# A fused convolution and two feed-forward layers in fp32r: up tiles that rotate past a spare PSUM pair, up beginnings two tiles ahead, and whole down products at three ends

### Which function is being tuned?

```python
w = exp(weight_gen - max(weight_gen, -1)); w = w / (sum(w, -1) + 1e-09)
out = einsum('bshk,bskhg->bshg', w, x_unfolded)      # 7 taps, causal, B=2, S=4096, D=192

g = x @ w_gate                                       # 192 x 1536
x1 = (g * (1.0 / (1.0 + exp(-g))) * (x @ w_val)) @ w_out    # 1536 x 192

h = x1 @ w_in                                        # 192 x 2048
out = (h * clip(h + 3.0, 0.0, 6.0) / 6.0) @ w2_out   # 2048 x 192
```

### What does the change do?

- Where ups stand alone, three PSUM pairs rotate rather than two with one exception: in periods 0 and 1 gated step 2 uses the free `acc_pair` as before, and steps 3 and 4 use the pairs of steps 0 and 1; in period 16 plain step 2 now uses `acc_pair[1]`, and all later ones are turned by one. Steps 3 and 4 wait for the tiles of the step three before, not two.
- The beginning of a step stands two steps ahead of its rest (`ups_ahead`), and `gated_opening` and `plain_opening` no longer make their own beginning.
- At the ends of periods 0, 15 and 16 the last up step no longer begins any down in halves: `finish_downs` is gone, and `down_alone` takes five downs (period 0) or six (15 and 16) whole.
- Each weight piece that ScalarE prepares (`weight_hi`) in period 0 and later stands one turn later, the first of them moving from before period 0 into it, and one operation of the next block's convolution moves from before period 0 into it, behind tile 7.

```diff
--- before.py
+++ after.py
@@ -104,8 +104,8 @@
     dn_piece = {(y, c): place_of("down", y, c) + 1 for y, chunks in ((1, C1), (2, C2)) for c in range(chunks)}
 
 
-    turns = [(0, n) for n in range(PIECES1 + STAGES - OWN)] + [(1, n) for n in range(LAG, N1)]
-    splits_at = {turn: q for q, turn in zip(range(OWN, PIECES), turns)}
+    turns = [(0, n) for n in range(PIECES1 + STAGES - OWN + 1)] + [(1, n) for n in range(LAG, N1)]
+    splits_at = {turn: q for q, turn in zip(range(OWN - 1, PIECES), turns)}
 
 
     BUFFERS = STAGES + 3
@@ -195,10 +195,24 @@
         def softmax_in(i):
             return isinstance(i, int) and i in (1, 2)
 
-        def free_pair(i, n):
-            if n == 2 and isinstance(i, int) and i < 2:
-                return acc_pair[i + 1]
+        def gated_pair(i, n):
+            if isinstance(i, int) and i < 2:
+                if n == 2:
+                    return acc_pair[i + 1]
+                if (i == 0) == (n > 2):
+                    return up_pair[(n + 1) % 2]
             return up_pair[n % 2]
+
+        def plain_pair(i, j):
+            if isinstance(i, int) and i == BLOCKS:
+                if j == 2:
+                    return acc_pair[1]
+                if j > 2:
+                    return up_pair[(j + 1) % 2]
+            return up_pair[j % 2]
+
+        def plain_bank(i, n):
+            return plain_pair(i, (n - N1) // 2)[:, n % 2, :]
 
 
 
@@ -508,9 +522,9 @@
                 wait(act, s_hid_lo, g - 1)
                 act.wait_ge(s_first, g + 1)
                 if n < N1:
-                    nc.scalar.activation(buf, free_pair(i, n)[:, 0, :], ACT.Silu).then_inc(s_bent, 1)
+                    nc.scalar.activation(buf, gated_pair(i, n)[:, 0, :], ACT.Silu).then_inc(s_bent, 1)
                 else:
-                    nc.scalar.activation(buf, up_bank[n % 4][:, :], ACT.Relu, bias=half_col[:, 0:1],
+                    nc.scalar.activation(buf, plain_bank(i, n), ACT.Relu, bias=half_col[:, 0:1],
                                          scale=1.0 / 6.0).then_inc(s_bent, 1)
 
             def round_hi(i, n):
@@ -605,7 +619,6 @@
             act.wait_ge(s_shifted, 2)
             exponentials(TAPS, EARLY * TAPS)
             nc.scalar.activation(warm[:, 1:2], half_col[:, :], ACT.Silu)
-            weight_hi(OWN - 1)
             periods(act, period)
 
             rows = out_rows[:, :].rearrange("p (t d) -> p t d", t=STEPS)
@@ -792,10 +805,10 @@
                 dve.wait_ge(s_bent, g + 1)
                 if n < N1:
                     dve.wait_ge(s_val, i * N1 + n + 1)
-                    nc.vector.tensor_tensor(buf, buf, free_pair(i, n)[:, 1, :], ALU.mult).then_inc(s_hidden, 1)
+                    nc.vector.tensor_tensor(buf, buf, gated_pair(i, n)[:, 1, :], ALU.mult).then_inc(s_hidden, 1)
                 else:
 
-                    nc.vector.scalar_tensor_tensor(out=buf, in0=buf, scalar=1.0, in1=up_bank[n % 4][:, :],
+                    nc.vector.scalar_tensor_tensor(out=buf, in0=buf, scalar=1.0, in1=plain_bank(i, n),
                                                    op0=ALU.min, op1=ALU.mult).then_inc(s_hidden, 1)
 
             def tile_lo(i, n):
@@ -853,7 +866,7 @@
             in2_gaps = [(N1 - 2, 0), (N1 - 2, 1)]
             conv_gaps = [(n, slot) for n in range(N1) for slot in range(2) if (n, slot) not in out_gaps + in2_gaps]
 
-            conv1_gaps = sorted([(n, 1) for n in range(N1 - 1)] + [(9, 0)])
+            conv1_gaps = sorted([(n, 1) for n in range(N1 - 1)] + [(7, 0), (9, 0)])
             conv2_gaps = sorted([(0, 0)] + [(n, 1) for n in range(N1 + 1)] + [(5, 0), (7, 0), (9, 0), (N1 - 1, 0)])
 
             def between(i, n, slot):
@@ -1010,10 +1023,13 @@
 
             def up_ready(at):
                 i, kind, n = steps[at]
-                if kind == "gated" and n == 2 and i < 2:
+                rotated = i < 2 if kind == "gated" else i == BLOCKS
+                if rotated and n == 2 and kind == "gated":
                     pe.wait_ge(s_in1_lo, 2 * i + 2)
-                elif kind == "gated" and n == 4 and i < 2:
-                    pe.wait_ge(s_hidden, tiles_by[at - 4])
+                elif rotated and n == 2:
+                    pe.wait_ge(s_mid, BLOCKS)
+                elif rotated and n in (3, 4):
+                    pe.wait_ge(s_hidden, tiles_by[at - 3])
                 elif at >= 2:
                     pe.wait_ge(s_hidden, tiles_by[at - 2])
                 if kind == "gated":
@@ -1030,7 +1046,7 @@
             def operands(at):
 
                 i, kind, n = steps[at]
-                pair = free_pair(i, n) if kind == "gated" else up_pair[n % 2]
+                pair = gated_pair(i, n) if kind == "gated" else plain_pair(i, n)
                 first, second = pair[:, 0, :], pair[:, 1, :]
                 if kind == "gated":
                     return 1, (first, n * P), (second, F1 + n * P), n * P
@@ -1076,14 +1092,18 @@
                 mm = up_tail(HIGH, x, y, col, k - 3)
                 return mm.then_inc(s_first, 1) if k == 5 else mm
 
-            def up_alone(at):
-                up_begin(at)
-                up_begin(at + 1)
-                for one in (at, at + 1):
-                    pe.wait_ge(s_halves, one + 1)
-                    for k in range(6):
-                        low_up(one, k)
-                        high_up(one, k)
+            def up_rest(at):
+                pe.wait_ge(s_halves, at + 1)
+                for k in range(6):
+                    low_up(at, k)
+                    high_up(at, k)
+
+            def ups_ahead(at, tiles):
+
+                for one in range(at, at + tiles):
+                    up_rest(one)
+                    up_begin(one + 2)
+                up_rest(at + tiles)
 
             def may_finish_downs():
                 pe.wait_ge(s_down_half, down_steps[0])
@@ -1130,6 +1149,9 @@
                 high_up(at, 3)
                 low_up(at, 5)
                 high_up(at, 4)
+                if i == 0 and n == N1 - 1:
+                    high_up(at, 5)
+                    return
                 may_begin_down(di, d)
                 down_main(LOW, d, 0)
                 high_up(at, 5)
@@ -1177,6 +1199,9 @@
 
             def begin_two_downs(i, j, c, d, last_up):
 
+                if i >= BLOCKS - 1 and j == N2 // 2 - 1:
+                    last_up()
+                    return
                 may_begin_down(i, c)
                 down_main(LOW, c, 0)
                 last_up()
@@ -1259,20 +1283,11 @@
                 high_up(at, 4)
                 begin_two_downs(i, j, c, d, lambda: high_up(at, 5))
 
-            def finish_downs(*tiles):
-                may_finish_downs()
-                for n in tiles:
-                    down_tail(LOW, n, 0)
-                    down_main(HIGH, n, 0)
-                    down_tail(LOW, n, 1)
-                    down_main(HIGH, n, 1)
-                    down_main(HIGH, n, 2).then_inc(s_down, 1)
-
-            def down_alone(i, n, first=False, last=False):
+            def down_alone(i, n, last=False):
 
                 y, k, tiles = layer_tile(n)
-                if first:
-                    wait(pe, s_down, tile_no(i, n))
+                if n in (N1 - LAG - 1, TILES - LAG - 2):
+                    pe.wait_ge(s_down, tile_no(i, n))
                 down_ready(i, n)
                 hi, lo, end = hid_hi[:, n % RING, :], hid_lo[:, n % RING, :], k == tiles - 1
                 if last:
@@ -1356,37 +1371,38 @@
                         mm = up_main(HIGH, z, y, z_col, product, first=True)
                         if product == 1:
                             mm.then_inc(s_halves, 1)
-                for at in (0, 1):
-                    pe.wait_ge(s_halves, at + 1)
-                    for k in range(3):
-                        low_up(at, k)
-                        high_up(at, k)
+                pe.wait_ge(s_halves, 1)
+                for k in range(3):
+                    low_up(0, k)
+                    high_up(0, k)
                 pe.wait_ge(s_in1_lo, 2)
                 pe.wait_ge(s_w_lo, up_piece[1, 0])
-                for at in (0, 1):
-                    for k in range(3, 6):
-                        low_up(at, k)
-                        high_up(at, k)
+                for k in range(3, 6):
+                    low_up(0, k)
+                    high_up(0, k)
+                up_begin(2)
+                ups_ahead(1, LAG - 2)
 
             def first_period():
                 first_up_tiles()
-                up_alone(number[0, "gated", 2])
                 gated_opening(0, LAG, 0)
                 for n in range(LAG + 1, N1):
                     gated_step(0, n, n - LAG - 1, 0, n - LAG)
                 transpose_input1()
-                finish_downs(N1 - LAG - 1)
-                for n in range(N1 - LAG, N1):
-                    down_alone(0, n, first=n == N1 - LAG)
+                for n in range(N1 - LAG - 1, N1):
+                    down_alone(0, n)
 
             def period(i):
```

(23 more changed lines are left out.)

### Where does the old version spend its time?

The page is one execution under the profiler, slowest core; times in us unless marked ns, Lnnn a source line. Parts: engine busy times, 40 slices in busy tenths (PEclk is TensorE's granted clock), DMA queues, the critical chain, the costliest instruction groups (busy, mean ns, idle before and its releaser), DMA issues.

```text
span 1194.7 us, 26153 instructions
## 1 busy us (share of the span) xinstructions
PE 1183.1 (99%) x10424; PEld 1043.1 (87%) x10424; DVE 875.2 (73%) x1336; ACT 632.7 (53%) x1101; POOL 38.4 (3%) x38
## 2 busy tenths in 40 slices
PE   8999999999999999999999999999999999999998
PEld 6889888888998889988899888999988899888876
DVE  8778787967768677786867769677686776864665
ACT  5556547365463645546455463654636455464554
POOL 5321000000000000000000000000000000000000
PEclk9999999999999999999999999999999999999999
DMA  7312030020301103020020200202011020100000
GB/s 207 120 41 65 2 78 1 13 67 1 78 1 17 62 3 77 1 54 25 7 72 1 61 18 11 68 1 78 1 20 59 2 77 1 36 10 7 8 12 17
DMA packets 77777, 44.29 MB, mean 37 GB/s; under 512 B 54260, under 2 KB 69876, under 8 KB 77552
## 3 DMA queue, kind: packets, MB, share of 16 engines
q1 hardware_dynamic: 77680, 42.82, 13.6%
HBM read 30.99 MB, written 11.80 MB: 36 GB/s over the span
## 4 chain that ended last, share of the span: by engine, by line
PE 97%; DVE 1%; ACT 1%; DMA 0%; issue 0%; SPq 0%; ACTq 0%
PE up_pair L971 36%; PE acc L986 25%; PE up_pair L977 18%; PE acc L993 16%; DMA window<-in_x_dram 0%; PE acc L1281 0%; PE acc L1283 0%; PE acc L1282 0%; PE acc L1285 0%; PE acc L1286 0%; ACT hidden L513 0%; DVE hidden L798 0%; DVE up_pair L680 0%; PE acc L1329 0%; PE acc L971 0%
## 5 line engine op out<-in xcount | busy, mean ns | idle before, releaser
L971 PE MATMUL up_pair<-in_hi,up_hi 64*128 64x512 f32 x1272 | 350.1, 389 | 4.1 <-DVE hidden L795 2.6
L971 PE MATMUL up_pair<-in_lo,up_hi 64*128 64x512 f32 x1272 | 348.4, 386 | 0.0
L971 PE MATMUL up_pair<-in_hi,up_lo 64*128 64x512 f32 x1272 | 348.3, 386 | 0.0
L993 PE MATMUL acc<-hid_hi,dn_tail 64*128 64x512 f32 x872 | 337.0, 386 | 0.1
L986 PE MATMUL acc<-hid_hi,dn_hi 64*128 64x512 f32 x872 | 337.1, 387 | 0.0
L986 PE MATMUL acc<-hid_lo,dn_hi 64*128 64x512 f32 x872 | 336.8, 386 | 0.0
L993 PE MATMUL acc<-hid_lo,dn_tail 64*128 64x512 f32 x872 | 336.7, 386 | 0.0
L986 PE MATMUL acc<-hid_hi,dn_lo 64*128 64x512 f32 x872 | 336.7, 386 | 0.0
L798 DVE SCALAR_TENSOR_TENSOR hidden<-hidden,up_pair 128x512 f32<-128x512 f32 x256 | 175.7, 687 | 191.0 <-ACT hidden L513 191.0
L803 DVE TENSOR_TENSOR hid_lo<-hidden,hid_hi 128x512 fp32r<-128x512 f32 x448 | 308.9, 689 | 1.2 <-ACT hid_hi L520 0.4
L513 ACT ACTIVATE hidden<-up_pair,half_col 128x512 f32<-128x512 f32 x256 | 176.2, 689 | 217.6 <-DVE hid_lo L803 159.2
(11 more groups left out here) (146 smaller groups left out, 1391.7 us busy)
## 6 DMA issues: line engine op xcount, KB each, us to landing
window<-in_x_dram SPq DMA_DIRECT2D x14, 960.0 KB, 5.4
out_dram<-out_rows SPq DMA_DIRECT2D x360, 16.0 KB, 1.5
turned_dram<-in_turned SPq DMA_DIRECT2D x56, 96.0 KB, 4.7
out_main<-turned_dram SPq DMA_DIRECT2D x14, 256.0 KB, 2.9
in_tail<-turned_dram SPq DMA_DIRECT2D x28, 128.0 KB, 3.1
stage<-in_moe_w_out_dram SPq DMA_DIRECT2D x7, 384.0 KB, 3.5
taps<-in_weight_gen_dram SPq DMA_DIRECT2D x1, 1456.0 KB, 7.7
stage<-in_moe_w_in_dram SPq DMA_DIRECT2D x4, 256.0 KB, 4.7
```

Of the source, the lines that this page charges most:

```text
L971: return nc.tensor.matmul(dst[:, :], w[lane[half], col:col + P], a[lane[half], :], start=first and product == 0, stop=False)
L993: return nc.tensor.matmul(acc[y][1], dn_tail[y][lane[half], k, :], a[lane[half], n % RING, :], start=half == HIGH and product == 0 and k == 0,
```

### What were the times without the change?

| | |
|---|---|
| time, median of 3 (lowest to highest) | 1195.74 us (1195.58 to 1197.41) |
| the profiled execution: its time, its span | 1196.48 us, 1194.7 us |
| TensorE matmul (PE) busy | 1183.1 us, 99% |
| TensorE weight load (PEld) busy | 1043.1 us, 87% |
| VectorE (DVE) busy | 875.2 us, 73% |
| ScalarE (ACT) busy | 632.7 us, 53% |
| share of PE in the chain that ended last | 97% |
| granted TensorE clock, mean | 1.0 |

### What happened to the run time?

New time over old: 0.9957, so close to no change.

The kernel after the change takes 1191.32 us (median of 6, 1190.85 to 1192.85), the kernel before 1195.80 us on the same chips (median of 6). The medians are 4.5 us, or 0.4%, apart. The ratio is 0.9957, with a 95% interval of 0.9947 to 0.9968, which is 3.8 to 6.3 us: faster, as was forecast, and inside the forecast range.

What follows compares the result with a forecast made beforehand. PE, in a matmul for 99% of the span, bounds the kernel; only idle time at three starts and ends can go. 2.1 + 1.3 - 0.3 + 0.3 + 0.8 + 1.0 = 5.2 us gives 1190.5 us, between 1189.2 and 1193.0.

Steps and rivals of the forecast that it cites:

- The start of period 0: In period 0's start, PE's 1.7 us wait for gated products and the opening's stop of about 0.35 go: 2.1 us saved.
- the way to a slower kernel: Starts stay bound by VectorE and ScalarE, weight pieces hold PE back about 3.2 us: 1197.8 us; chance of slower 0.03.
- The start of period 1: PE's 0.9 us wait for gated products and the opening's stop go, 1.3 us; new VectorE waits take back 0.3.
- The end of period 0: At period 0's end, one down in halves is made whole, saving 0.3 us.
- The sum of slots: Period 16's end, 6.84 us, done whole is 1 + 25 slots of about 0.23, or 5.95 us: 0.8 saved.
- The end of period 15: Whole downs at period 15's end save the same 0.8 us as at period 16's end, refills left in.
- Period 16: Start and end of period 16 together give at most 1.27 us; 1.0 us was taken.
- 2.4 on paper: Period 16's start and end, 1.6 and 0.8 us, before its limit is applied.
- The cap: Period 16's low parts, ready 1.27 us before the last down tile needs them, begin no earlier: at most 1.27 us gained.
- The beginnings two steps ahead: At each opening, beginnings two ahead remove the stop while PE waits for its own beginning, about 0.35 us.

### Why was the prediction right, and where it was not?

The forecast was 1190.5 us and faster with a chance of 0.87; measured were 1191.32 us against 1195.80, 4.5 us where 5.2 were forecast. The interval of the ratio, 3.8 to 6.3 us, holds both, so the forecast is judged by stretches of the timelines of TensorE (PE). The main cause is the one forecast: with three PSUM pairs in rotation PE no longer waits for VectorE to read an up tile where no down tiles stand between. That took 2.35 us out of the start of period 0 and 1.12 out of that of period 1, three quarters of the 4.69 us that the five touched stretches give; with the starts' part of the change alone the kernel took 1192.23 us.

- **The start of period 0**, forecast 2.1 us: 2.35 measured. The terms, a wait and the stop of 0.35 us at the opening, were the right ones, but the wait was taken at its listed 1.7 us. It cost 2.0: products started 2.14 us apart there (21.70 and 23.84) where 0.23 is usual, and the next one came 0.11 late, the refill behind a stop. With the 0.35 that makes 2.36. The gain needed the weight piece and the convolution operation to move out of the way: with both back in front of the period the start took 0.88 us more. The prediction named these moves as the way to a slower kernel; at this place they were a condition of the gain, and no gated step was held back by a weight piece.
- **The start of period 1**, forecast 1.3 us with 0.3 to come back through new waits on VectorE: 1.12 measured. The 0.3 was a fair size: 1.42 us of stops went, and one of 0.25 us for tile 3's product came, too short for the list of waits. When the low parts of layer two's input were made behind tiles 6 and 8 and not 2 and 3, this start became 0.36 us shorter.
- **The end of period 0**, forecast +0.3 us: -0.26 measured. This is the step that failed. The sum of slots (a slot is the 0.23 us from one start to the next) was right in its sign, for with the ends' part of the change alone the stretch became 0.19 us shorter. It counted only PE. The transposes of the next block's input stand behind the ups, and they need the last convolution sum. PE came 2.3 us earlier, VectorE had one operation more in the period, and the halves of a down that had stood between the ups and the transposes were gone. The transposes began 0.72 us behind the last up product, where 0.15 was enough with the ends alone. Neither part of the change does this by itself: with the starts' part alone the stretch is 0.02 us longer than before. With that sum one tile earlier in VectorE's queue, and nothing else changed, the stretch fell by 0.57 us and the kernel took 1190.59 us.
- **The end of period 15**, forecast 0.8 us: 0.71. Before, one slot stood unpaired and PE stopped twice, for 0.33 us each with the refill; after, one change from half-array to whole-array products is left, which costs 0.19. That makes 0.7, where the prediction allowed about 0.1 for it.
- **Period 16**, forecast 1.0 us from 2.4 on paper, because the low parts were ready only 1.27 us before the last down: 0.77 measured. The cap was real, and it lay where the prediction looked, in the chain of bend on ScalarE, product and low part on VectorE, which with two hidden buffers turns once in 2.05 us. It was set a little too high: the last down but one meets its low part first. Before the change that part was ready 0.98 us ahead, not 1.27, and after it PE starts there 0.06 us behind it, with a refill; that leaves about 0.8. Two runs show the cap. Starts alone gave 0.45 us there and ends alone 0.53, but together 0.77 and not 0.98. And with a third hidden buffer in that period it became 1.57 us shorter.
- **The beginnings two steps ahead** were given credit for a stop of 0.35 us in each opening. With the rotation kept and the beginnings grouped as before, only period 0 became longer, by 0.35 us; in periods 1 and 16 the next wait took the stop up. So this half of the change brings 0.35 us in all. The sum did not suffer, since the 0.3 for new waits in period 1 and the limit in period 16 stood in it.

Forecast 5.2, the terms came to 4.69 us: 0.56 less at the end of period 0, 0.23 less in period 16, 0.09 less at the end of period 15, 0.25 more at the start of period 0 and 0.12 more at that of period 1. That the sum is so near is in part luck, since these miss in both directions. The difference of the two profiled spans, 5.3 us, would have seemed to confirm the forecast; 0.82 us of it lies behind the first transpose of the output, where the last store took 3.2 us to land in one execution and 2.3 in the other.

On stops, the Trainium skill, in "TensorE: Matmul & The Clock Gate", section "Single matmul latency", gives (398 + N)/2.4 ns for one warm bf16 matmul, 379 ns as an estimate for N of 512. The trace is within 2% of it for the half-array fp32r products here: their mean is 386 to 387 ns (the profile models the ends of matmuls), while starts in a full stream are 227 ns apart. Where a product waited for the end of the one before it, the starts were 0.44 to 0.46 us apart and not 0.23.

### What carries over to other kernels?

Where one engine is busy 99% of the time, the gain is in the few places where it drains, and each of them should be counted to the next wait on every engine, not only in slots of the busy one: PE coming 2.3 us sooner, with the half products gone that had stood in between, turned a harmless place in VectorE's queue into a wait. When two improvements act on one stretch, search for the slower chain beneath it; here a swap of two operations, or a third buffer, gave 1.2 to 1.6 us in a period where more PSUM and paired products had given 0.77. Compare stretches between the same events rather than two spans, since a single last store can move the span by 0.8 us.

### What did the hardware show that was not expected?

- A wait listed in the profile is shorter than what it costs. The listed 0.96 us in period 16 stands between starts 1.34 us apart (1154.33 and 1155.67) where 0.23 is usual, and the next start is 0.34 behind it: 1.22 us in all. A short stop is not listed at all. Before the change the first product behind each opening's beginning started 0.46 us behind the last of it, 0.06 of that idle; after it step 5 of period 1 begins 0.37 us behind the product before it. Neither is in a line of the waits, and they cost 0.35 and 0.25 us.
- Products over all 128 rows behind products over 64 rows, and the other way round, start 0.31 us apart and then 0.34 with nothing to wait for, about 0.2 us more than in a stream where 0.23 is usual. The Trainium skill says in "TensorEngine Tiling (Array Packing)", section "Key Properties", that changing the tiling mode drains TensorE; the trace agrees, with this size. By this size two more changes explain why moving the transposes between two whole downs won only 0.22 us.
- The LOW and HIGH streams of half-array products need not keep the order of the program: one can run a slot behind the other. In the last up step of period 16 two products stood alone at the end after the change (starts at 1177.00 and 1177.22 us), a slot of 0.23 us more than with the third buffer, where only one did. What sets this skew was not tried.
